# Banded attention: the value product turned round, two heads as column tiles of the PE array

## The chip, the cores and the metric

The kernel runs on one core of a Trainium2 chip. The metric is the device time of one execution in microseconds (us). Engines are named as in the profile: PE (TensorE, matrix products), PEld (its weight loads, which overlap the products), DVE (VectorE), ACT (ScalarE), POOL (GpSimd) and SP (SyncE, which here only issues DMAs).

## The reference

A banded attention feeds a top-1 mixture of experts, and that feeds a second one with fixed capacity. Only the attention part is touched:

```python
B, H, S, D = 4, 8, 768, 64            # n_global = 8, n_local = 96
scores = (q @ k.T) / sqrt(D)
keep = (pos_k < n_global) | ((rel >= 0) & (rel < n_local))
scores = where(keep, scores + slope[h] * -dist, -1e9)
a = exp(scores - max(scores)); a = a / (sum(a) + 1e-9)
out = a @ v                            # float32 throughout
x = moe2(moe(out))
```

## The kernel before

The 32 (batch, head) matrices are taken as 16 pairs of heads. A pair has six blocks of 128 queries (`QT` = 6); because the mask is a band, a block needs only its own 128 keys and a second tile of 128 keys (the 96 before it and the 32 first ones), so a block is `BAND` = 256 columns wide, and 128 in block 0. One step is one block for both heads of the pair. A loop body (`two_pairs`) is two pairs, so `STEPS2` = 12 steps, s = 0 to 11; the first body and the last stand outside the loop.

All order is written by hand, with semaphores, one program per engine. At step s:

- PE (`pe_banded`): `score(s+2)`, six fp32r products of 256 columns on half-height tiles (64 rows, one half for each head), two at a time; `turn_probs(s)`, four transposes of the exponentials into bank `ps_pT[:, 0]`; `value(s-1)`; and at s = 1, 3, 5, 7, 9, 11 `turn`, four transposes of q and k of a later pair. `value` multiplies, for each head, the turned exponentials as the stationary side (128 x 128) with 128 columns of v as the moving side: 64 of this head, and 64 more that the next write to the same bank overwrites or nobody reads. Its output has queries as partitions, in `ps_o`, one bank for three steps (a band of three steps, b = s // 3).
- DVE (`dve_banded`): `bias_scores(s+2)` (bias and row minimum), `keep_turned(s)` (copies the turned exponentials from PSUM to SBUF and signals `p_kept`), `low_qk` at even steps (low part of q and k after a turn), and `norm(b)` at s = 1, 4, 7, 10 (1/sum, then one product of 128x384 from `ps_o` into `x_sb`).
- ACT (`act_banded`): `exp(s)` for both heads, and `high_qk` at even steps (high part of the turned q and k).
- POOL makes the bias of the next pair. SP loads q, k and v two pairs ahead and stores `x_sb` when `normed` says a pair is done.

What sets the order around the change: `turn_probs(s)` waits for `exped` (ACT) and for `p_kept` of step s-1, since there is one bank for turned exponentials; `value(s)` waits for `p_kept` of step s, and where a band begins, for `normed` of the band that used the same `ps_o` bank; `score(s)` waits for `biased` of step s-2. After attention `pe_logits` waits for the last `normed` and transposes `x_sb` (L875), and multiplies by the gate weights (L902).

Of the kernel before, what the change touches and what calls it, by code (L numbers as in the profile page):

```python
# [57 lines left out]
def program(nc, q, k, v, n_global, n_local, wg1, wog, w11, w12, wg2, w21, w22, out):  # L58
# [8 lines left out]
    with ExitStack() as ctx:  # L67
# [6 lines left out]
        def sem(name):  # L74
            return ctx.enter_context(nc.semaphore(name))
# [10 lines left out]
        def at(name, offset, shape, dt=f32):  # L86
            return nc.alloc_sbuf_tensor_at(name, shape, dt, offset=base + offset)
# [49 lines left out]
        q_part = [at("q_high", starts[4], [P, 2, S], f32r), at("q_low", lows, [P, 2, S], f32r)]  # L137
        k_part = [at("k_high", starts[5], [P, 2, QT, KS], f32r), at("k_low", lows + 8 * S, [P, 2, QT, KS], f32r)]
        arena_p = at("arena_p", starts[6], [P, 6 * S])

        parts_p = [arena_p[:, 2 * S * a:2 * S * (a + 1)] for a in range(3)]
        SLOTS = 2
# [108 lines left out]
        p_turned = sem("p_turned")  # L251
        p_kept = sem("p_kept")
        valued = sem("valued")
        normed = sem("normed")
        x_stored = sem("x_stored")
        dest_copied = sem("dest_copied")
# [74 lines left out]
        def parts_of(i):  # L331

            return [(vn, 0)] if i == 0 else [(va, i - 1), (vn, i)]
# [83 lines left out]

        SCORE_BANKS = [ps_s[:, 0, :], ps_s[:, 1, :], ps_s[:, 2, :], ps_pT[:, 1, :]]
        STEPS2 = 2 * QT

        def turns_of(first, last_one):

            turns = {0: (0, 0), 1: (0, 1), 2: (0, 2)} if first else {1: (0, 2)}
            if not last_one:
                turns.update({3: (1, 0), 5: (1, 1), 7: (1, 2), 9: (2, 0), 11: (2, 1)})
            return turns
# [7 lines left out]
        def width(i):  # L434

            return P if i == 0 else BAND

        def pe_banded(pe):

            def turn(pair, nth, par, g):  # L440

                if g == 0:

                    pe.wait_ge(qk_in[par], nth * 64 + 64)
                if not (isinstance(pair, int) and pair == 0):

                    pe.wait_ge(qk_kept, pair * 3 + g)
                tiles = [(kn, t) for t in range(QT)] + [(qn, t) for t in range(QT)]
                for j, (src, t) in enumerate(tiles[4 * g:4 * g + 4]):
                    last = nc.tensor.transpose(turn_bank(pair, g)[:, j * P:(j + 1) * P], src[:, par, t, :], ident[:])  # L450
                last.then_inc(qk_turned, 1)

            def score(it, s):
                par, i = s // QT % 2, s % QT
                if i == 0:

                    pe.wait_ge(qk_kept, it * 6 + s // QT * 3 + 3)

                pe.wait_ge(biased, it * 24 + 2 * s - 2 + ATT0)
                a, w = KS * (i - 1) + GK if i else 0, width(i)  # L460
                for n, (qa, ka) in enumerate(TERMS):
                    for hh in range(2):
                        rows = slice(D * hh, D * hh + D)
                        band = k_part[ka][rows, par].rearrange("p t c -> p (t c)")[:, a:a + w]
                        last = nc.tensor.matmul(SCORE_BANKS[(2 * s + hh) % 4][:, 0:w], q_part[qa][rows, par, i * P:(i + 1) * P], band,  # L465
                                                start=(n == 0), stop=(n == len(TERMS) - 1))
                        if n == len(TERMS) - 1:
                            last.then_inc(scored, 1)

            def turn_probs(it, s):  # L470

                pe.wait_ge(exped, it * 24 + 2 * s + 2 + ATT0)

                pe.wait_ge(p_kept, it * 12 + s + ATT0)
                for hh in range(2):
                    for c in range(width(s % QT) // P):
                        at = hh * BAND + c * P
                        last = nc.tensor.transpose(ps_pT[:, 0, at:at + P], probs_b[:, s % STEPS_HELD, hh, c * P:(c + 1) * P], ident[:])  # L478
                last.then_inc(p_turned, 1)

            def value(it, s):
                par, i = s // QT, s % QT
                if i == 0:

                    pe.wait_ge(v_in[par], it * 96 + 96)
                if i % 3 == 0:

                    pe.wait_ge(normed, it * 4 + s // 3 - 1 + NORM0)

                pe.wait_ge(p_kept, it * 12 + s + 1 + ATT0)  # L490
                for hh in range(2):
                    at = i % 3 * P + hh * D
                    parts = parts_of(i)
                    for c, (tiles, t) in enumerate(parts):

                        a = t * P + D * hh
                        last = nc.tensor.matmul(ps_o[:, i // 3, at:at + P], probsT_b[:, s % STEPS_HELD, hh, c * P:(c + 1) * P],  # L497
                                                tiles[:, par, a:a + P], start=(c == 0), stop=(c == len(parts) - 1))
                    last.then_inc(valued, 1)

            def two_pairs(it, first, last_one):
                for s in range(STEPS2):
                    if s + AHEAD < STEPS2 or not last_one:
                        score(it, s + AHEAD)
                    turn_probs(it, s)
                    if s > 0:
                        value(it, s - 1)
                    elif not first:
                        value(it - 1, STEPS2 - 1)
                    if s in turns_of(first, last_one):  # L510

                        nth, g = turns_of(first, last_one)[s]
                        turn(it * 2 + nth + 1, it + (nth + 1) // 2, (nth + 1) % 2, g)
                if last_one:
                    value(it, STEPS2 - 1)

            for g in range(3):
                turn(0, 0, 0, g)
            for s in range(AHEAD):
                score(0, s)  # L520
            two_pairs(0, True, False)
            with pe.Fori(1, LAST) as it:
                two_pairs(it, False, False)
            two_pairs(LAST, False, True)


# [97 lines left out]
        def dve_banded(dve):  # L624
# [41 lines left out]
            def keep_turned(it, s):  # L666
                dve.wait_ge(p_turned, it * 12 + s + 1 + ATT0)

                dve.wait_ge(valued, it * 24 + 2 * (s - STEPS_HELD) + 2 + ATT0)
                w = width(s % QT)  # L670
                src = ps_pT[:, 0, :].rearrange("p (h c) -> p h c", h=2)
                nc.vector.tensor_copy(probsT_b[:, s % STEPS_HELD, :, 0:w], src[:, :, 0:w]).then_inc(p_kept, 1)  # L672

            def norm(it, b):

                s = sums_b[:, 6 * b:6 * b + 6]
                dve.wait_ge(valued, it * 24 + 6 * b + 6 + ATT0)
                nc.vector.tensor_scalar(s, s, 1e-9, None, ALU.add)
                dve.drain()  # L679
                nc.vector.reciprocal(s, s)  # L680
                dve.drain()
                o3 = ps_o[:, b % 2, 0:3 * P].rearrange("p (i c) -> p i c", c=D)
                dst = x_sb[:, bass.ds(it * 2 + b // 2, 1), 3 * (b % 2):3 * (b % 2) + 3, :].rearrange("p a i (h c) -> p (a i h) c", c=D)
                nc.vector.tensor_tensor(dst, o3, s.unsqueeze(2).to_broadcast([P, 6, D]), ALU.mult).then_inc(normed, 1)

            def two_pairs(it, first, last_one):
                for s in range(STEPS2):
                    if s + AHEAD < STEPS2 or not last_one:
                        bias_scores(it, s + AHEAD)
                    keep_turned(it, s)  # L690
                    if s in splits_of(first, last_one):
                        nth, g = splits_of(first, last_one)[s]
                        low_qk(it * 2 + nth + 1, (nth + 1) % 2, g)
                    if s % 3 == 1 and s > 3:
                        norm(it, s // 3 - 1)
                    elif s == 1 and not first:
                        norm(it - 1, 3)
                if last_one:
                    norm(it, 3)
# [50 lines left out]
        def act_banded(act):  # L750
# [18 lines left out]
            def exp(it, s):  # L769
                i, w = s % QT, width(s % QT)  # L770
                for hh in range(2):
# [3 lines left out]
                    if hh == 0:  # L775

                        act.wait_ge(p_turned, it * 12 + s + 1 - STEPS_HELD + ATT0)
                        if i % 3 == 0:
# [2 lines left out]
                    nc.scalar.activation(probs_b[:, s % STEPS_HELD, hh, 0:w], neg_b[:, s % STEPS_HELD, hh, 0:w], ACT.Exp, scale=-1.0,  # L781
                                         bias=min_s[:, slot:slot + 1], accum_out=sums_b[:, 2 * s + hh:2 * s + hh + 1]).then_inc(exped, 1)

            def two_pairs(it, first, last_one):
                for s in range(STEPS2):
                    exp(it, s)
                    if s in splits_of(first, last_one):
                        nth, g = splits_of(first, last_one)[s]
                        high_qk(it * 2 + nth + 1, (nth + 1) % 2, g)

            for g in range(3):
                high_qk(0, 0, g)
# [1389 lines left out]
```

## Time and profile before

| | before |
|---|---|
| median of 3 runs | 1070.39 us (1070.38 to 1073.24) |
| the profiled execution | 1070.77 us |
| its span, first to last instruction | 1068.9 us |
| PE busy | 951.0 us, 89% |
| DVE busy | 711.2 us, 67% |
| ACT busy | 415.3 us, 39% |

Attention runs from about 14 us to about 233 us, the logits follow, then the two expert stages. The profile's page gives busy shares over the whole span; the windows and the timeline give them for a stretch. Matmuls are pipelined: the length of a matmul record is a latency, and what a matmul costs in a stream is the distance from its start to the next start.

### The profile page before, as it was taken

The page shows a single profiled execution, that of the slowest core. Times are in us where ns is not written, and L with a number is a line of the kernel's source. Part 1 is how long each engine was busy: PE and PEld are TensorE (multiplying, and loading weights), DVE is VectorE, ACT ScalarE, POOL GpSimd, SP SyncE. Part 2 cuts the span into 40 slices and gives each one's busy share as a digit, 9 for nine tenths or more (in the row PEclk, how much of TensorE's full clock was granted, in tenths as well). Part 3 has the DMA queues.
Part 4 walks back from the last instruction along what each step waited for, and adds up shares of the span by engine and source line. Part 5 has one row for each costly group of instructions (what it writes and reads, how often), then busy time and mean ns, then how long its engine had stood idle before and what let it go on. Part 6 is the DMA issues. An engine that isn't in the chain of part 4 may idle for free.

```text
span 1068.9 us, 22001 instructions
## 1 busy us (share of the span) xinstructions
PE 951.0 (89%) x6298; PEld 807.4 (76%) x6301; DVE 711.2 (67%) x1887; ACT 415.3 (39%) x886; POOL 188.6 (18%) x247
## 2 busy tenths in 40 slices
PE   6999999998699999999999994444599999999994
PEld 4788888877388888888888883333388989898984
DVE  5788888868776869877787775655535554464521
ACT  3555555545552525525535251000033433342410
POOL 1222222400011111111111110000113123321211
PEclk8999999999699999999999997555599999999997
DMA  9566666424271425334443343000134444535100
GB/s 212 129 144 143 143 143 144 113 71 169 74 261 55 159 77 196 128 121 144 137 166 117 121 128 123 2 2 2 32 109 151 170 154 175 188 136 189 56 30 29
DMA packets 146567, 129.38 MB, mean 121 GB/s; under 512 B 102464, under 2 KB 114752, under 8 KB 146368
## 3 DMA queue, kind: packets, MB, share of 16 engines
q1 hardware_dynamic: 137696, 99.68, 30.8%
q0 software_dynamic: 8800, 28.84, 8.0%
q8 instruction: 33, 0.54, 0.2%
q14 instruction: 38, 0.31, 0.1%
HBM read 107.79 MB, written 20.71 MB: 120 GB/s over the span
## 4 chain that ended last, share of the span: by engine, by line
PE 74%; DVE 12%; issue 6%; DVEq 3%; SPq 2%; DMA 1%; ACT 1%; ACTq 0%; POOL 0%; POOLq 0%
PE ps_s L1207 14%; PE ps_o L1230 13%; PE ps_o L1572 8%; PE ps_s L1556 6%; PE ps_pT L1556 6%; PE ps_o L497 4%; PE ps_s L1572 4%; PE ps_pT L478 3%; PE ps_t L1733 3%; PE ps_s L465 3%; PE ps_pT L1218 2%; DVE arena_p L672 2%; DVE product L1417 1%; DVEq L679 1%; PE ps_t L1193 1%
## 5 line engine op out<-in xcount | busy, mean ns | idle before, releaser
L1230 PE MATMUL ps_o<-w_split_parts,hs 128*128 x696 | 169.4, 399 | 5.3 <-issue 5.3
L1207 PE MATMUL ps_s<-w_split_parts,xs 128*128 x696 | 165.5, 393 | 0.9 <-ACT xs L1299 0.9
L1230 PEld LDWEIGHTS ps_o<-w_split_parts,hs 128*128 128x128 f32 x696 | 130.5, 191 | 32.6 <-issue 5.6
L1417 DVE SCALAR_TENSOR_TENSOR product<-y_sb,wg_all 128x512 bf16<-128x512 f32 x224 | 145.8, 688 | 12.3 <-issue 6.9
L1207 PEld LDWEIGHTS ps_s<-w_split_parts,xs 128*128 128x128 f32 x696 | 128.5, 188 | 26.5 <-issue 1.2
L781 ACT ACTIVATE arena_p<-arena_p,min_s 128x256 f32<-128x256 f32 (+1 forms) x192 | 91.7, 484 | 12.1 <-DVE min_s L661 10.9
L1572 PE MATMUL ps_o<-w_split_parts,hs 128*128 128x512 f32 x384 | 94.4, 397 | 0.0
L1408 DVE TENSOR_TENSOR w_split_parts<-raw,w_split_parts 128x1024 f32 (+1 forms) x68 | 78.7, 1220 | 19.2 <-ACT w_split_parts L1318 17.8
L1572 PEld LDWEIGHTS ps_o<-w_split_parts,hs 128*128 128x128 f32 x384 | 70.2, 188 | 16.2 <-ACT hs L1606 2.9
L1652 DVE TENSOR_TENSOR w_split_parts<-raw,w_split_parts 128x1024 fp32r<-128x1024 f32 x56 | 68.7, 1226 | 19.2 <-ACT w_split_parts L1614 19.2
L1307 ACT ACTIVATE hs<-ps_pT 128x512 fp32r<-128x512 f32 x58 | 31.6, 596 | 112.8 <-PE ps_pT L1218 108.6
L661 DVE CUSTOM_DVE_ANT_0 arena_p<-ps_s,arena_b 128x256 f32<-128x256 f32 (+1 forms) x144 | 53.9, 391 | 28.6 <-PE ps_s L465 12.8
L1556 PE MATMUL ps_s<-xs,w_split_parts 128*128 128x384 f32 x384 | 71.2, 341 | 1.5 <-issue 1.5
L497 PE MATMUL ps_o<-vn,arena_p 128*128 128x128 f32 x384 | 71.6, 275 | 0.0
L1556 PEld LDWEIGHTS ps_s<-xs,w_split_parts 128*128 128x128 f32 x384 | 68.9, 192 | 2.8 <-issue 1.7
L1556 PE MATMUL ps_pT<-xs,w_split_parts 128*128 128x384 f32 x384 | 69.2, 334 | 0.0
L1642 DVE SCALAR_TENSOR_TENSOR hs<-ps_s,hs 128x384 fp32r<-128x384 f32 x32 | 17.7, 553 | 76.8 <-ACT hs L1606 76.8
L1599 ACT ACTIVATE xs<-ps_t 128x512 fp32r<-128x512 f32 x22 | 13.2, 598 | 141.9 <-PE ps_t L1543 141.7
L1556 PEld LDWEIGHTS ps_pT<-xs,w_split_parts 128*128 128x128 f32 x384 | 66.8, 188 | 0.0
L1318 ACT ACTIVATE w_split_parts<-raw 128x1024 f32 (+1 forms) x64 | 62.5, 1056 | 8.7 <-issue 8.7
L478 PE MATMUL ps_pT<-ident,arena_p 128*128 128x128 f32 x352 | 59.6, 288 | 5.8 <-DVE arena_p L672 5.3
L1606 ACT ACTIVATE hs<-ps_s 128x384 fp32r<-128x384 f32 x32 | 15.8, 492 | 119.8 <-PE ps_s L1556 119.8
(303 smaller groups left out, 1729.8 us busy)
## 6 DMA issues: line engine op xcount, KB each, us to landing
raw<-in_moe_w SPq DMA_DIRECT2D x32, 2048.0 KB, 9.1
y_rows<-y_sb POOLq DMA_DIRECT2D x31, 256.0 KB, 2.3
kn<-in_k SPq DMA_DIRECT2D x32, 192.0 KB, 3.5
qn<-in_q SPq DMA_DIRECT2D x32, 192.0 KB, 3.5
vn<-in_v SPq DMA_DIRECT2D x32, 192.0 KB, 2.9
x_rows<-arena_x SPq DMA_DIRECT2D x96, 64.0 KB, 1.6
va<-in_v SPq DMA_DIRECT2D x32, 120.0 KB, 2.7
wg_rows<-in_moe_w_gate SPq DMA_DIRECT2D x1, 2048.0 KB, 8.2
```

What stands on the lines that cost most here:

```text
L478: last = nc.tensor.transpose(ps_pT[:, 0, at:at + P], probs_b[:, s % STEPS_HELD, hh, c * P:(c + 1) * P], ident[:])
L497: last = nc.tensor.matmul(ps_o[:, i // 3, at:at + P], probsT_b[:, s % STEPS_HELD, hh, c * P:(c + 1) * P], tiles[:, par, a:a + P], start=(c ...
L661: nc.vector.tensor_tensor_reduce(out=neg_b[:, s % STEPS_HELD, hh, 0:w], in0=SCORE_BANKS[(2 * s + hh) % 4][:, 0:w], in1=bias[:, par, hh, a: ...
L781: nc.scalar.activation(probs_b[:, s % STEPS_HELD, hh, 0:w], neg_b[:, s % STEPS_HELD, hh, 0:w], ACT.Exp, scale=-1.0, bias=min_s[:, slot:slo ...
L1207: last = nc.tensor.matmul(ps_s[:, f, :], xs[:, a, c * P:(c + 1) * P], weights(par, w, cols), start=(n == 0), stop=(n == len(passes) - 1))
L1230: last = nc.tensor.matmul(ps_o[:, 0, :], hs[:, a, c * P:(c + 1) * P], weights(par, 2 + w, slice(c * DM, (c + 1) * DM)), start=(n == 0), st ...
L1318: nc.scalar.activation(weights(par, 2 * kind, cols), raw[:, kind, cols], ACT.Copy).then_inc(hi_done, 1)
L1408: low = nc.vector.tensor_tensor(weights(par, 2 * kind + 1, cols), raw[:, kind, cols], as_f32(weights(par, 2 * kind, cols)), ALU.subtract)
L1417: nc.vector.scalar_tensor_tensor(product[:, e % 2, :], y_sb[:], 1.0, wg_all[:, e, :], ALU.mult, ALU.mult, accum_out=log_now[:, e:e + 1])
L1556: last = nc.tensor.matmul(HID_BANKS[f % 4], ws[:, par, w, at:at + P], xs2[:, a, c, :], start=(n == 0), stop=(n == len(passes) - 1))
L1572: last = nc.tensor.matmul(OUT_BANKS[j], hs2[:, a, c, j * P:(j + 1) * P], ws[:, par, 2 + w, f * DM:(f + 1) * DM], start=(half == 0 and n == ...
L1652: low = nc.vector.tensor_tensor(ws[:, 1 - par, 2 * kind + 1, cols], raw[:, kind, cols], as_f32(ws[:, 1 - par, 2 * kind, cols]), ALU.subtract)
```

## The change

In `value` the sides are swapped: v (128 keys x 64 columns of one head) is stationary, and the turned exponentials (128 queries) are moving. Head 0 writes partitions 0 to 63 of `ps_o` and head 1 partitions 64 to 127; the loops are ordered key tile outside, head inside. The output is now transposed (head and channel as partitions). So after each band of three steps ACT copies the 128x384 block to a new SBUF tile `o_cols` (`copy_cols`, signal `o_copied`), PE transposes its three 128x128 blocks back into the same bank (`turn_back`, signal `o_turned`), and `norm` reads the bank as before, one step later (s = 2, 5, 8, 11). In four of twelve steps (`KEPT_BY_ACT`) ACT makes the copy of the turned exponentials in place of DVE.

```diff
+        o_cols = at("o_cols", 4 * sum(sizes), [P, 3 * P])
+        o_copied = sem("o_copied")
+        o_turned = sem("o_turned")
+        KEPT_BY_ACT = (2, 4, 8, 10)
...
# pe_banded, value
-                for hh in range(2):
-                    at = i % 3 * P + hh * D
-                    parts = parts_of(i)
-                    for c, (tiles, t) in enumerate(parts):
-                        a = t * P + D * hh
-                        last = nc.tensor.matmul(ps_o[:, i // 3, at:at + P], probsT_b[:, s % STEPS_HELD, hh, c * P:(c + 1) * P],
-                                                tiles[:, par, a:a + P], start=(c == 0), stop=(c == len(parts) - 1))
-                    last.then_inc(valued, 1)
+                parts, at = parts_of(i), i % 3 * P
+                for c, (tiles, t) in enumerate(parts):
+                    for hh in range(2):
+                        a, end = t * P + D * hh, c == len(parts) - 1
+                        last = nc.tensor.matmul(ps_o[hh * D:hh * D + D, i // 3, at:at + P], tiles[:, par, a:a + D],
+                                                probsT_b[:, s % STEPS_HELD, hh, c * P:(c + 1) * P], start=(c == 0), stop=end)
+                        if end:
+                            last.then_inc(valued, 1)
+            def turn_back(it, b):
+                pe.wait_ge(o_copied, it * 4 + b + 1)
+                for i in range(3):
+                    last = nc.tensor.transpose(ps_o[:, b % 2, i * P:(i + 1) * P], o_cols[:, i * P:(i + 1) * P], ident[:])
+                last.then_inc(o_turned, 1)
...
# pe_banded, two_pairs, after value and before turn
+                    if s % 3 == 1 and s > 1:
+                        turn_back(it, s // 3 - 1)
+                    elif s == 1 and not first:
+                        turn_back(it - 1, 3)
...
# dve_banded, norm
-                dve.wait_ge(valued, it * 24 + 6 * b + 6 + ATT0)
+                dve.wait_ge(o_copied, it * 4 + b + 1)
                 nc.vector.tensor_scalar(s, s, 1e-9, None, ALU.add)
                 dve.drain()
                 nc.vector.reciprocal(s, s)
                 dve.drain()
+                dve.wait_ge(o_turned, it * 4 + b + 1)
...
# dve_banded, two_pairs
-                    keep_turned(it, s)
+                    if s not in KEPT_BY_ACT:
+                        keep_turned(it, s)
-                    if s % 3 == 1 and s > 3:
+                    if s % 3 == 2 and s > 2:
                         norm(it, s // 3 - 1)
...
# act_banded
+            def keep_turned(it, s):
+                act.wait_ge(p_turned, it * 12 + s + 1 + ATT0)
+                act.wait_ge(valued, it * 24 + 2 * (s - STEPS_HELD) + 2 + ATT0)
+                w = width(s % QT)
+                src = ps_pT[:, 0, :].rearrange("p (h c) -> p h c", h=2)
+                nc.scalar.activation(probsT_b[:, s % STEPS_HELD, :, 0:w], src[:, :, 0:w], ACT.Copy).then_inc(p_kept, 1)
+            def copy_cols(it, b):
+                act.wait_ge(valued, it * 24 + 6 * b + 6 + ATT0)
+                if not (isinstance(it, int) and it == 0 and b == 0):
+                    act.wait_ge(o_turned, it * 4 + b)
+                nc.scalar.activation(o_cols[:], ps_o[:, b % 2, 0:3 * P], ACT.Copy).then_inc(o_copied, 1)
                 for s in range(STEPS2):
                     exp(it, s)
+                    if s - 1 in KEPT_BY_ACT:
+                        keep_turned(it, s - 1)
+                    if s % 3 == 1 and s > 1:
+                        copy_cols(it, s // 3 - 1)
+                    elif s == 1 and not first:
+                        copy_cols(it - 1, 3)
```

## Rows read from the trace of the kernel before

**Rows 1.** The page: busy time, share and instructions by engine
```profile
PE 951.0 (89%) x6298; PEld 807.4 (76%) x6301; DVE 711.2 (67%) x1887; ACT 415.3 (39%) x886; POOL 188.6 (18%) x247
```

**Rows 2.** Busy time by window, one pair (start:end, length, then engines)
```profile
core 0: us, PE busy (x) PEld busy (x) DVE busy (x) ACT busy (x) POOL busy (x), PEclk, DMA share, GB/s
103.82:117.08 13.26, 12.89 (x116) 11.15 (x116) 11.39 (x43) 7.83 (x30) 3.29 (x3) 1.00 0.63 143
```

**Rows 3.** Waits from 34 to 233 us: total us, times, longest
```profile
PEld ps_pT L478 <- DVE arena_p L672: 9.7, 24, 0.6
SPq L1991 <- PE ps_o L497: 57.1, 14, 7.4
```

**Rows 4.** Timeline of PE, a plain step (start, length, count); two stretches
```profile
105.83 0.39 PE L465 MATMUL ps_s<-k_high,q_high 64*128 64x256 f32 x2
106.39 0.66 PE L478 MATMUL ps_pT<-ident,arena_p 128*128 128x128 f32 x4
106.88 0.39 PE L497 MATMUL ps_o<-va,arena_p 128*128 128x128 f32 x2
107.55 0.39 PE L497 MATMUL ps_o<-vn,arena_p 128*128 128x128 f32 x2
...
107.86 0.38 PE L465 MATMUL ps_s<-k_high,q_high 64*128 64x256 f32 x1
107.87 0.38 PE L465 MATMUL ps_pT<-k_high,q_high 64*128 64x256 f32 x1
```

**Rows 5.** Groups by line and shape, 34 to 233 us, and the value product's sources
```profile
L497 PE MATMUL ps_o<-vn,arena_p 128*128 128x128 f32 x368 | 68.7, 275 | 0.0
L478 PE MATMUL ps_pT<-ident,arena_p 128*128 128x128 f32 x331 | 55.8, 287 | 5.8 <-DVE arena_p L672 5.3
L497 PEld LDWEIGHTS ps_o<-vn,arena_p 128*128 128x128 f32 x368 | 54.6, 192 | 0.0
```

**Rows 6.** Timeline around the 32-column product L902 (a column tile, 128*32), after attention
```profile
239.72 0.60 PE L875 MATMUL ps_o<-ident,arena_x 128*128 128x128 f32 x4
240.07 1.18 PE L902 MATMUL ps_pT<-lxs,wgs 128*32 128x256 f32 x8
...
241.09 0.60 PE L875 MATMUL ps_o<-ident,arena_x 128*128 128x128 f32 x4
```

**Rows 7.** The instructions of line 902 (ns: min/median/max, first and last start in us)
```profile
L902 PEld LDWEIGHTS ps_pT<-lxs,wgs x96: 106/108/112, 238.3 to 265.1; 128*32 128x32 f32 x96
L902 PE MATMUL ps_pT<-lxs,wgs x96: 276/279/362, 238.3 to 265.2; 128*32 128x256 f32 x96
```

**Rows 8.** Timeline of DVE: one band's norm, and the copy of turned exponentials
```profile
105.95 0.16 DVE L678 TENSOR_SCALAR sums<-sums 128x6 f32<-128x6 f32 x1
107.06 0.41 DVE L661 CUSTOM_DVE_ANT_0 arena_p<-ps_s,arena_b 128x256 f32<-128x256 f32 x1
107.74 0.69 DVE L672 COPY arena_p<-ps_pT 128x512 f32<-128x512 f32 x1
108.35 0.68 DVE L645 SCALAR_TENSOR_TENSOR q_low<-ps_t,q_high 128x512 fp32r<-128x512 f32 x1
```

**Rows 9.** Timeline of ACT after a turn
```profile
105.94 0.60 ACT L766 ACTIVATE q_high<-ps_t 128x512 fp32r<-128x512 f32 x1 [1.64 <-PE ps_t L450]
106.43 0.50 ACT L781 ACTIVATE arena_p<-arena_p,min_s 128x256 f32<-128x256 f32 x1
107.33 0.19 ACT L781 ACTIVATION_READ_ACCUMULATOR arena_p<-arena_p,min_s 128x1 f32 x1
```

**Rows 10.** An ACT read of 128x384 from PSUM in a later stage (ns, as rows 7)
```profile
L1606 ACT ACTIVATE hs<-ps_s x32: 492/492/493, 781.2 to 1042.5; 128x384 fp32r<-128x384 f32 x32
```

**Rows 11.** Timeline of the end of attention
```profile
232.20 0.39 PE L497 MATMUL ps_o<-vn,arena_p 128*128 128x128 f32 x2
232.62 0.17 DVE L678 TENSOR_SCALAR sums<-sums 128x6 f32<-128x6 f32 x1 [1.25 <-PE ps_o L497]
```

**Rows 12.** Timeline of the first steps: PE waits in the first pairs
```profile
30.34 0.66 PE L450 MATMUL ps_t<-ident,kn 128*128 128x128 f32 x4 [2.18 <-DMA qn<-in_q]
```

More of the change, by code:

```diff
@@ L139, in program @@
         arena_p = at("arena_p", starts[6], [P, 6 * S])
+        o_cols = at("o_cols", 4 * sum(sizes), [P, 3 * P])
+        assert 4 * (sum(sizes) + 3 * P) <= WSPLIT // 2
         parts_p = [arena_p[:, 2 * S * a:2 * S * (a + 1)] for a in range(3)]
@@ L515, in two_pairs @@
                     value(it, STEPS2 - 1)
+                    turn_back(it, 3)
             for g in range(3):
@@ L693, in two_pairs @@
                         low_qk(it * 2 + nth + 1, (nth + 1) % 2, g)
-                    if s % 3 == 1 and s > 3:
+                    if s % 3 == 2 and s > 2:
                         norm(it, s // 3 - 1)
-                    elif s == 1 and not first:
+                    elif s == 2 and not first:
                         norm(it - 1, 3)
@@ L789, in two_pairs @@
                         high_qk(it * 2 + nth + 1, (nth + 1) % 2, g)
+                if last_one:
+                    copy_cols(it, 3)
             for g in range(3):
```

## The prediction

> **What bounds the kernel now.** The page gives PE as the busiest engine over the whole span [rows 1], but the change lies in one stage, so I read that stage: attention, about 14 to 233 us. Cut by pair of heads, a window in the middle lasts 13.26 us, at the full granted clock (1.00), with PE busy 12.89, DVE 11.39 and ACT 7.83 [rows 2]; the next two pairs take 13.32 and 13.30. Then the waits: from 34 to 233 us the only stall of size on PE is `turn_probs` waiting for DVE's copy, 9.7 us in 24 waits, 0.6 to 0.7 us a pair on the weight-load side [rows 3]; of the 13.3 us of a pair less 12.9 busy I count 0.45 as lost to it. So PE is the bound, with DVE close behind, and the timeline shows what a PE step is made of. A plain step runs from 105.83 to 107.86, 2.03 us: scores, four transposes from 106.39, and eight value passes from 106.88 to 107.55 plus 0.11, one every 0.112 us [rows 4]. Eight, since each of the four fp32 products of a step leaves two matmul records, while a transpose leaves one [rows 5]. A step with a `turn` is 0.44 longer, block 0 has four value passes.
>
> I call 0.112 us a slot. A value record of 128 fp32 columns lasts 275 ns, an L902 record of 256 columns lasts 279 [rows 5, 7], so a fp32 pass of 128 columns streams about as long as 256 columns of the other type; the slot is the streaming, and turning the operands round (still 128 moving columns) does not shorten it. Any gain must come from two heads running at once.
>
> **Value product.** Two half-tile score products start at 107.86 and 107.87, so two tiles can run side by side [rows 4]; but those are halves of the rows, each with data of its own partitions. Column halves are not in this trace. Bounds: nothing overlaps (8 slots, as now) or everything does (4). The order is head 0 twice, head 1 twice; records start in order, and the two passes of one head use one tile, so head 1's first pass can start with head 0's second: starts at 0, 1, 1, 2, 2, 3, 3, 4, which is 5 slots for 8 passes, and 3 for 4 in block 0. I take this, as the nearest row shows two tiles together. Per pair: 5 x 3 + 1 = 16 slots, 1.78 us. Weight loads: 192 ns for 128 columns and 108 for 32 [rows 5, 7] make 136 for 64 by a straight line, so two of them fit where one large one and its slot fit now.
>
> **Turning back.** Two bands a pair, three transposes each, 6 slots: +0.67 us a pair on PE. `turn_back(b)` waits for `o_copied`; behind it on PE stand `turn`, the next scores and so everything. ACT's copy of 128x384 should take 0.49 us [rows 10]. It can start when the band's last value pass is done, and between that and `turn_back` PE has scores, transposes and another value product, some 1.6 us: hidden, with 1 us to spare; without that cover it would cost 0.7 us twice a pair.
>
> **Seams between tile shapes.** From full tiles to score tiles, the last value pass starts at 107.66 and the next weights only at 107.86, instead of being loaded ahead; the first product thus comes 0.2 us later than in a seamless stream. The change adds seams: full to column tile in every step (6 a pair), and column tile to full where `turn` or `turn_back` follows `value` (4 a pair); value to score existed. The nearest row for column tiles is L902 (128*32): its first record starts at 240.07, right after the last of four L875 (239.72 + 0.60 less its length 0.27 is 240.05), and eight of them end so that L875 follows at 241.09, 1.04 us for nine starts of 0.112 to 0.116 [rows 6]. The first is long (the 362 ns maximum against 279 [rows 7]) because it waits its turn. No loss at either seam. Bounds 0 to 0.2 us each, 0 to 2.0 a pair; I take 0, as L902 is the nearer shape.
>
> On this the Trainium skill speaks against the change: "TensorEngine Tiling (Array Packing)", section "Key Properties", says that a change of tiling mode, unlike a change of tile, drains TensorE. By that rule ten seams would cost 2.0 us a pair and the kernel would lose; the rows agree for the row tiles and not for L902. That is a rival below.
>
> **DVE and ACT.** DVE loses two of six copies a pair, 0.61 us each start to start (107.74 to 108.35), keeps the norm, 1.1 us (105.95 to 107.06), and moves it a step later, out of the step in which DVE also makes the low part of k [rows 8]. Its busy time falls from 11.39 to 10.0 us a pair [rows 2]. The copy that holds PE today comes behind that low part and the norm, so about half of the 0.45 us stall should go. The norm now waits for `o_copied` and `o_turned`; behind it stands `bias_scores` of the next step, but both signals come from the PE step before, so it should not wait. ACT gains two copies of turned exponentials and two column copies, about 2 x 0.5 + 2 x 0.45 = 1.9 us on 7.83. Its tightest spot: after a turn, `high_qk` at 105.94, then `exp(3)` until 107.42 [rows 9], then the new copy until 108.0; PE wants it at 108.15 once value is three slots shorter. Close, hidden. Cost of the rest: 0 to 0.3 us a pair. SP: its stores follow the norm one step later; it waits 4.1 us a pair for the values today (57.1 in 14), so it has cover [rows 3].
>
> **The sum.** 1.78 - 0.67 + 0.22 = 1.33 us a pair. The first pair waits for DMA and start-up instead (2.18 us for q at 30.34 [rows 12]), so I count 15 pairs: 20.0 us. At the end the last norm stands on a longer path: three slots shorter, plus ACT's copy 0.49 and its signals 0.2, plus transposes 0.5, while the two small operations on the sums (0.5 us from 232.62 [rows 11]) go beside them: +0.4 to +0.8, take 0.6. The span falls by 19.4: 1070.8 - 19.4 = 1051.4 for the profiled execution. That one lies 0.4 above the median, so **1051**. Everything after attention runs the same instructions, shifted.
>
> **Rivals.**
> Side by side fails: both heads still go one after the other (fp32's two passes, or both streams reading the same 128 partitions). For it: no row here has column halves at work. Against it: row halves do run together, and fp32 passes ask for columns at half the pace of the others. Then PE has 12.9 + 0.67 = 13.6 us plus a rest of stall, 13.7 a pair against 13.3: +6 over 15 pairs, +0.6 at the end, 1077 (1073 to 1082). This is the case on the slower side.
> Seams drain: at 0.2 us each, ten a pair take 2.0 against the gain of 1.33, +10 and 1081; at 0.1 each it still saves, 1066. It decides against the change from 0.13 us a seam.
> Copies become the bound: ACT's copy of turned exponentials stands behind `exp` and comes 0.2 to 0.4 late twice a pair, or DVE's idle gaps stay. The saving shrinks to 0.3 to 0.7 us a pair: 1060 to 1066. The skill's page on tiling, section "PSUM Bottleneck", warns that copies out of PSUM don't get faster with the tiles; the rows have DVE at 86% of a pair, which is why the case counts.
>
> **Chances.** Side by side with free seams and covered copies 0.60: 1042 (all stalls gone, 4.5 slots) to 1060. Copies bound 0.11. Seams 0.15: 1058 to 1083, a third of it within the bound of no change and a third above. No overlap 0.14, slower. A measurement of this kernel tells about 0.3% (3.2 us) from no change. Faster 0.74, same 0.07, slower 0.19. The range that leaves out less than 2 in 10 is 1043 to 1077.
>
> **What would show it.** Right: the value passes of two heads start together in pairs, a step's value takes about 0.56 us from first start to next operation, a pair 11.8 to 12.2 us, the DVE wait of `turn_probs` halves. Wrong: value passes all 0.112 apart (no overlap); the first value weights start after the last transpose has run out, with a gap of 0.1 to 0.2 (seams); new waits of `turn_probs` or `value` on an ACT copy, or of `turn_back` on `o_cols` (copies bound). If the pair takes 12 us and the kernel still gains little, the step on what follows attention was wrong.

## The result and the profile after

The changed kernel takes 1067.66 us (median of 20 runs) against 1072.21 us (20 runs of before, taken beside it): a ratio of 0.9955, 95% interval 0.994 to 0.997. It is faster by 0.45%, about 4.5 us, where 19.4 us were forecast. The profiled execution has a span of 1064.5 us against 1068.9.

The page of the changed kernel, busy times by engine, answers to [rows 1]; windows over two successive pairs of heads answer to [rows 2] (from one `turn` of q to the next):

```profile
PE 944.0 (89%) x6394; PEld 772.3 (73%) x6397; DVE 691.9 (65%) x1855; ACT 443.8 (42%) x950; POOL 187.8 (18%) x247
```

```profile
core 0: us, PE busy (x) PEld busy (x) DVE busy (x) ACT busy (x) POOL busy (x), PEclk, DMA share, GB/s
102.53:115.12 12.59, 12.49 (x123) 8.97 (x122) 10.17 (x40) 9.55 (x33) 3.30 (x3) 1.00 0.73 148
115.12:128.03 12.91, 12.55 (x123) 8.96 (x122) 10.28 (x40) 9.64 (x33) 3.29 (x3) 1.00 0.73 154
```

A pair takes 12.75 us on average, 0.54 less than the 13.29 of before; 1.33 less was forecast. PE is busy 12.5 of it, hardly less than the 12.89 of before.

The timeline of PE, one step and the start of its turn, answers to [rows 4]:

```profile
105.34 0.66 PE L483 MATMUL ps_pT<-ident,arena_p 128*128 128x128 f32 x4
105.93 0.44 PE L501 MATMUL ps_o<-arena_p,va 128*64 128x128 f32 x4
106.19 0.39 PE L501 MATMUL ps_o<-arena_p,vn 128*64 128x128 f32 x4
106.52 0.44 PE L455 MATMUL ps_t<-ident,kn 128*128 128x128 f32 x2
```

and its weight loads (the bracket is idle time before, and what ended it):

```profile
105.92 0.20 PEld L501 LDWEIGHTS ps_o<-arena_p,va 128*64 128x64 f32 x4 [0.17 <-issue]
106.51 0.42 PEld L455 LDWEIGHTS ps_t<-ident,kn 128*128 128x128 f32 x4 [0.17 <-issue]
```

Two things are to be seen. The four passes of one key tile take 0.26 us from first start to the next four, where four in a row took 0.45: the heads run side by side. And the first weights of the value product, like the first after it, come only 0.17 us after the ones before have ended; in [rows 4] the value products followed the transposes without a gap. The list of waits, 34 to 230 us, shows how often (us in total, times, longest):

```profile
PEld ps_o L501 <- issue: 15.1, 90, 0.2
PEld ps_o L510 <- issue: 5.1, 30, 0.2
PEld ps_t L455 <- issue: 4.6, 27, 0.2
PEld ps_pT L483 <- DVE arena_p L689: 6.1, 19, 0.6
```

The first three lines are new; the last answers to [rows 3], 9.7 before, so the wait for VectorE's copy has become smaller but is not gone.

After attention, PE starts the logits later after the last norm than before. The product that ends the last norm on DVE, and PE's first instruction of the logits, before and then after:

```profile
233.13 0.56 DVE L684 TENSOR_TENSOR arena_x<-ps_o,sums 128x384 f32<-128x384 f32 x1
234.90 0.66 PE L875 MATMUL ps_t<-ident,arena_x 128*128 128x128 f32 x2 [2.31 <-issue]
```

```profile
225.97 0.56 DVE L702 TENSOR_TENSOR arena_x<-ps_o,sums 128x384 f32<-128x384 f32 x1 [0.17 <-PE ps_o L510]
229.44 0.45 PE L917 MATMUL ps_t<-ident,arena_x 128*128 128x128 f32 x1 [3.50 <-issue]
```

The norm's product starts 7.2 us earlier than before; the logits begin only 5.5 us earlier, the first expert product (288.6 and 283.3) 5.3, and the span ends 4.4 earlier.

### The profile page after: what moved, and what is told of

Same layout as the page of the kernel before. It is cut to its first block, busy times and chain, and to the rows that moved or that the text cites. A ratio compares the mean times of both kernels' runs of the same rounds, so it can differ in the third digit from the quotient of the medians.

```text
span 1064.5 us, 22298 instructions
## 1 busy us (share of the span) xinstructions
PE 944.0 (89%) x6394; PEld 772.3 (73%) x6397; DVE 691.9 (65%) x1855; ACT 443.8 (42%) x950; POOL 187.8 (18%) x247
## 4 chain that ended last, share of the span: by engine, by line
PE 78%; DVE 9%; issue 5%; SPq 2%; DVEq 2%; ACT 1%; DMA 1%; ACTq 0%; POOL 0%; POOLq 0%
PE ps_o L1272 14%; PE ps_s L1249 14%; PE ps_o L1614 8%; PE ps_s L1598 6%; PE ps_pT L1598 6%; PE ps_s L1614 4%; PE ps_pT L483 4%; PE ps_o L501 4%; PE ps_s L470 3%; PE ps_t L1775 3%; PE ps_pT L1260 2%; PE ps_t L455 1%; PE ps_o L510 1%; PE ps_t L1235 1%; DVE arena_p L689 1%
## 5 line engine op out<-in xcount | busy, mean ns | idle before, releaser
L1656 ACT ACTIVATE w_split_parts<-raw 128x1024 fp32r<-128x1024 f32 x56 | 59.1, 1055 | 0.0
```

What stands on the lines that cost most here:

```text
L1656: nc.scalar.activation(ws[:, 1 - par, 2 * kind, cols], raw[:, kind, cols], ACT.Copy).then_inc(hi_done, 1)
```

## The experiments

Theory A: TensorE sets the pace, and the gain of the overlap is spent at the seams between tile shapes. Theory B: the copies on VectorE and ScalarE set the pace. Each run below is read by its time and by the length of a pair in its trace, which the stages behind attention do not disturb.

**The copies alone.** The kernel before with this edit:

```diff
-                    keep_turned(it, s)
+                    if s not in KEPT_BY_ACT:               # (2, 4, 8, 10), on VectorE
+                        keep_turned(it, s)
...
+                    if s - 1 in KEPT_BY_ACT:               # on ScalarE, after exp(it, s)
+                        keep_turned(it, s - 1)
```

> The kernel before, with only the four copies of turned exponentials per body moved to ScalarE; the value product stays as it was. Theory A (TensorE sets the pace; the change lost its gain at the seams between tile shapes): a pair loses at most its 0.45 us of stall, so 1 to 6 us faster than before. Theory B (the copies on VectorE and ScalarE set the pace): most of the measured gain comes from this part, 5 us or more, and the value product gives nothing.

Measured: 1062.59 us, ratio to before 0.9928 (0.9904 to 0.9951), more than the whole change. The window of one pair:

```profile
104.31:117.08 12.77, 12.77 (x116) 11.15 (x115) 10.26 (x40) 8.67 (x31) 3.30 (x3) 1.00 0.65 148
```

PE has no idle time left, in a pair that is 0.52 us shorter. The copies on VectorE held PE for 0.52 us a pair, and in this kernel the moved copies take all of it away. The gain in time, about 7.7 us by the ratio, is more than the 6 us at most of theory A, which had the stall at 0.45, and is the number that theory B asked for. What speaks for A here is the other reading: with the copies moved, PE is busy all the time.

**The value product without the copies.** The changed kernel with `KEPT_BY_ACT = ()`.

> The changed kernel with all copies of turned exponentials back on VectorE: the value product and the turning back alone. If the two parts of the change add up (copies -8 us, as the run with them alone showed), the value product alone gives +3 to +6 us against before, about 1075, with pairs of 13.3 us or more. If the value product does free TensorE and only the seams hide it, TensorE now waits for VectorE: pairs still 13.2 to 13.5 us, but with over 0.5 us of a pair in waits for the copy.

Measured: 1077.24 us, ratio to before 1.0033 (1.0012 to 1.0055). Two pairs:

```profile
109.88:123.07 13.19, 12.49 (x123) 8.96 (x121) 11.19 (x42) 8.59 (x31) 3.30 (x3) 1.00 0.67 140
123.07:136.58 13.51, 12.62 (x123) 8.96 (x121) 11.39 (x42) 8.67 (x31) 3.30 (x3) 1.00 0.69 147
```

The swap alone makes the kernel slower. Both alternatives of the expectation came true: the time is 3.5 us up, and PE's own work is down, to 12.55 us a pair, with 0.8 us of waits that take it back. So with all copies on VectorE it is these that set the pace, as in theory B. The two parts of the change add up within the intervals: +0.33% and -0.72% give -0.39%, and both together gave -0.45%.

**The swap without overlap, with and without seams.** Two edits of the changed kernel. In both each product starts its own sum and head 1 overwrites head 0, so part of the output is left out; what follows attention then runs on other numbers, so only the attention stage is compared, and the total times can't be held against the expected ones.

```diff
# full_tile_swap
-    matmul(ps_o[hh * D:hh * D + D, i // 3, at:at + P], tiles[:, par, a:a + D], ..., start=(c == 0), stop=end)
+    matmul(ps_o[:, i // 3, at:at + P], tiles[:, par, t * P:t * P + P], ..., start=True, stop=True)
# one_column_tile
+    matmul(ps_o[0:D, i // 3, at:at + P], tiles[:, par, a:a + D], ..., start=True, stop=True)
```

> The changed kernel, with v of both heads (128 columns) as the stationary side and output on all partitions: the same swap, but with full tiles, so neither overlap nor seams (head 1 overwrites head 0, sums over the key tiles are dropped). Theory A: against the run with one column tile it loses ten seams a pair at 0.15 to 0.17 us, 22 to 26 us faster than that one, about 1072. If seams are free as the prediction had it: the same time as that one within 3 us.

> The changed kernel, with both heads written to partitions 0 to 63, so both use the same column tile and nothing can run side by side; each product starts its own sum (head 1 overwrites head 0, sums over the key tiles are dropped). Seams are the same as in the changed kernel. Theory A: 8 slots in place of about 5 in a full step, 3.3 x 5 + 1 = 17 slots or 1.9 us a pair: 27 to 31 us slower than the changed kernel, about 1096. Theory B: much of that is hidden behind the copies, 5 to 15 us slower.

Measured: 1080.97 us for the full tiles; 1355.89 us with one column tile, nearly all of it behind attention. The pairs, full tiles and then one column tile:

```profile
107.70:121.10 13.40, 13.40 (x122) 11.76 (x121) 10.49 (x40) 9.58 (x33) 3.30 (x3) 1.00 0.62 142
```

```profile
100.93:115.71 14.78, 14.78 (x123) 11.34 (x122) 10.38 (x40) 9.64 (x33) 3.29 (x3) 1.00 0.56 132
```

In both PE is busy throughout, so the differences are PE's own. Between one column tile and the changed kernel lie 2.03 us a pair, where theory A said 1.9 and theory B much less. From the copies alone to the full-tile swap it is 13.40 - 12.77 = 0.63 us, the turning back (0.67 forecast). From full tiles to column tiles it is 14.78 - 13.40 = 1.38 us for ten seams: 0.138 us each. The timelines of PE, full tiles and then one column tile, show where it goes:

```profile
110.81 0.65 PE L483 MATMUL ps_pT<-ident,arena_p 128*128 128x128 f32 x4
111.30 0.61 PE L501 MATMUL ps_o<-arena_p,va 128*128 128x128 f32 x4
```

```profile
109.47 0.66 PE L483 MATMUL ps_pT<-ident,arena_p 128*128 128x128 f32 x4
110.06 0.65 PE L501 MATMUL ps_o<-arena_p,va 128*64 128x128 f32 x4
```

From the first transpose to the first value pass it is 0.49 us with full tiles and 0.59 with column tiles, and the four passes on va last 0.04 us longer: 0.14 us at one seam. From one column tile to the changed kernel's busy 12.52 it is 14.78 - 12.52 = 2.26 us: the overlap, 20 slots of 0.112 where 22 would be all and 16 were forecast. So once some of the copies are on ScalarE theory A holds, PE sets the pace, and its three prices are measured one by one.

**What a seam depends on.** The kernel before with one more small product ahead of each value product, into unused columns, of 128, 64 or 32 stationary columns, first with fp32 and then with fp32r operands:

```diff
+                nc.tensor.matmul(ps_o[0:M, i // 3, 448:512], ident[:, 0:M], ident[:, 0:64], start=True, stop=True)
# or, fp32r:
+                qs = q_part[0][:, (s + 3) // QT % 2]
+                nc.tensor.matmul(ps_o[0:M, i // 3, 448:512], qs[:, 0:M], qs[:, 0:64], start=True, stop=True)
```

> The kernel before, with one extra small product (identity times 64 columns, into unused columns of the output bank) ahead of each value product, on a full tile: the control for the next three. Two fp32 passes, no change of tile shape. 190 of them at 0.11 to 0.2 us on TensorE: 15 to 35 us slower than before.

> The same extra product with 64 stationary columns, output on partitions 0 to 63: two more changes of tile shape in each step. Seams that cost 0.15 us each: 0.3 us a step more than the control, some 55 us. Free seams: within 5 us of the control.

> The same with 32 stationary columns, the shape of the product whose seams showed nothing in the trace of before. If a 32-column tile really has free seams: within 5 us of the full-tile control. If it costs like 64 columns: some 55 us more, and what made the seams of that product free lies in something else (its type).

> The kernel before with the small extra product, now with fp32r operands (one pass) on a full tile: the control for the next. A pair takes 13.3 to 13.9 us.

> The same fp32r product with 32 stationary columns: the shape and the type of the gate product that showed no seam. If the type decides: within 0.2 us a pair of its control. If the seam is the same as with fp32: 1.2 to 1.4 us a pair more than its control, and the free seam at the gate product has another reason.

> The small fp32r product with 64 stationary columns, the width of the changed value product. If the type decides and not the width: a pair within 0.1 us of the fp32r control's 13.50. If 64 columns are a tile of their own with any type: 1.2 to 1.4 us more.

Measured (one run each): fp32 1083.2, 1106.0 and 1102.2 us for 128, 64 and 32 columns; fp32r 1077.0, 1075.2 and 1073.6. The windows of one pair, fp32 with 128, 64 and 32 columns, each from its own run:

```profile
110.01:124.11 14.10, 14.10 (x128) 12.49 (x127) 11.40 (x42) 7.70 (x29) 3.29 (x3) 1.00 0.59 134
```

```profile
103.09:118.56 15.47, 15.47 (x129) 12.46 (x128) 11.43 (x42) 7.70 (x29) 3.30 (x3) 1.00 0.55 126
```

```profile
102.27:117.58 15.31, 15.31 (x128) 12.15 (x127) 11.41 (x42) 7.70 (x29) 3.29 (x3) 1.00 0.55 128
```

and fp32r with 128, 32 and 64 columns:

```profile
109.41:122.91 13.50, 13.50 (x122) 11.82 (x121) 11.31 (x44) 7.78 (x29) 3.30 (x3) 1.00 0.60 140
```

```profile
107.06:120.54 13.48, 13.48 (x123) 11.80 (x121) 11.30 (x44) 7.79 (x29) 3.30 (x3) 1.00 0.62 141
```

```profile
107.11:120.59 13.48, 13.47 (x122) 11.79 (x121) 11.30 (x44) 7.79 (x29) 3.29 (x3) 1.00 0.63 142
```

With fp32 the twelve extra seams of a pair cost 1.37 us (64 columns) and 1.21 us (32), 0.10 to 0.11 each. With fp32r they cost nothing, with 32 columns and with 64. The width does not decide, the type does. An fp32 product makes two passes here and an fp32r product one, and these runs do not tell the type from the number of passes. Nor does this hold for the half-height tiles of the scores, which are fp32r too: in [rows 4] the first score product starts 0.20 us after the last value pass, where passes in a stream are 0.11 apart. The expected times for fp32 were too high (15 to 35 us and 55 us more; measured 11 for the full tile and 23 and 19 more), since they counted 190 extra products, and attention has 96 steps.

**The gate product as fp32**, in the kernel before, to see the same at the very place that the prediction rested on:

```diff
-    matmul(ps_pT[0:4 * E, g % 2, 0:2 * P], wgs[:, c, :], lxs[:, g % 2, a, c, :], ...)
+    matmul(ps_pT[0:4 * E, g % 2, 0:2 * P], as_f32(wgs[:, c, :]), as_f32(lxs[:, g % 2, a, c, :]), ...)
```

> The kernel before, with the gate product of the logits stage (32 columns) read as fp32 in place of fp32r, so in two passes. If the type decides, its first weights now start 0.1 to 0.2 us late after the full-tile transposes and those after it too, in each of the 12 groups; if not, they are loaded ahead as before. The stage gets longer by the second pass in any case.

Measured: 1099.7 us, the stage longer by its second pass. Its weight loads:

```profile
241.59 0.42 PEld L875 LDWEIGHTS ps_t<-ident,arena_x 128*128 128x128 f32 x4 [0.41 <-issue]
...
242.62 3.16 PEld L902 LDWEIGHTS ps_pT<-lxs,wgs 128*32 128x32 f32 x16 [0.17 <-issue]
```

The same product now has a gap at both of its seams. The weight loads of the kernel before, at the place of [rows 6], have none:

```profile
240.05 0.92 PEld L902 LDWEIGHTS ps_pT<-lxs,wgs 128*32 128x32 f32 x8
240.98 0.48 PEld L875 LDWEIGHTS ps_o<-ident,arena_x 128*128 128x128 f32 x4
```

**The loops the other way round**: both key tiles of head 0, then both of head 1, in the changed kernel.

> The changed kernel with the loops of the value product the other way round: both key tiles of head 0, then both of head 1. If overlap needs neighbouring passes of different tiles, only the middle of a step overlaps: about 7 slots in place of 4 or 5, 2 to 3 slots x 5 steps = 1.1 to 1.7 us a pair more, pairs of 13.9 to 14.4 us. If TensorE can start a product of the other tile ahead of order: pairs stay at 12.75.

Measured: 1070.88 us (one run), and two pairs as in the changed kernel:

```profile
105.59:118.19 12.60, 12.51 (x122) 8.98 (x121) 10.18 (x40) 9.57 (x33) 3.29 (x3) 1.00 0.70 148
118.19:131.10 12.91, 12.57 (x123) 8.99 (x122) 10.27 (x40) 9.64 (x33) 3.29 (x3) 1.00 0.73 154
```

In program order a step is now va, vn for head 0 and va, vn for head 1, yet the timeline reads:

```profile
113.60 0.45 PE L501 MATMUL ps_o<-arena_p,va 128*64 128x128 f32 x4
113.87 0.39 PE L501 MATMUL ps_o<-arena_p,vn 128*64 128x128 f32 x4
```

The four passes on va, two of each head, still come first. Head 1's passes on va start before head 0's passes on vn, which stand ahead of them in the program. (The records don't name the head; a head has only two passes on va in a step, so four are those of both.) The kernel before has its loops in this same order, with full tiles, and there the trace keeps it: [rows 4] has two passes on va at 106.88 and the last two, on vn, at 107.55. The order of the loops is without effect on the pair.

**Fewer seams.** The changed kernel with `turn_back` and `turn` placed between `turn_probs` and `value` (six added seams a pair in place of ten):

```diff
                     turn_probs(it, s)
-                    value(it, s - 1)
                     turn_back(...)
                     turn(...)
+                    value(it, s - 1)
```

> The changed kernel, with the turning back and the turn of q and k placed ahead of the value product, next to the transposes that are full tiles too: four of ten added seams a pair go. Theory A: 0.6 us a pair, 8 to 10 us faster than the changed kernel, about 1058, less what an earlier wait for the column copy costs. Theory B, or free seams: no gain, 0 to 5 us slower by the earlier waits.

Measured: 1064.54 us, ratio to before 0.9946 (0.9926 to 0.9965), pairs of 12.45. PE's busy time falls by the expected four seams, from 12.52 to 11.95 us, 0.14 us each, but half of it comes back as waits for VectorE's copy:

```profile
102.57:114.85 12.28, 11.94 (x122) 9.03 (x121) 10.20 (x40) 9.57 (x33) 3.30 (x3) 1.00 0.77 152
114.85:127.47 12.62, 11.95 (x123) 9.03 (x122) 10.29 (x40) 9.65 (x34) 3.29 (x3) 1.00 0.76 156
```

The 8 to 10 us of theory A did not come: in time the kernel can't be told from the changed one, as the intervals of the two ratios overlap (0.9926 to 0.9965 and 0.994 to 0.997). PE's busy time confirms the price of the seams; the time of the whole kernel does not show it.

**And fewer waits.** The same with `KEPT_BY_ACT = (0, 2, 4, 6, 8, 10)`, beside the copies alone once more:

> The changed kernel with turning back and turns ahead of the value product, and in addition the two narrow copies of a body (steps 0 and 6) on ScalarE. The run with the full tiles first had pairs of 12.45 us with some 0.5 us of waits for VectorE's copy; without seams and waits TensorE's own work would be 12.0. If VectorE's queue makes the waits: pairs of 12.1 to 12.3 us, 2 to 4 us faster than that run, about 1061. If ScalarE is now as late as VectorE was: 12.4 to 12.6 and no gain.

> The copies alone once more, beside the best form with column tiles. By the sums so far (pairs of 12.77 us, but no longer way from the last value product to the logits) it stays about 8 us faster than before, at 0.992 to 0.994 of its time, and within 2 us of the form with full tiles first.

```profile
104.02:116.21 12.19, 11.94 (x123) 9.08 (x121) 10.19 (x41) 9.96 (x35) 3.29 (x3) 1.00 0.78 159
116.21:128.34 12.13, 11.92 (x122) 8.95 (x121) 9.71 (x37) 9.84 (x35) 3.29 (x3) 1.00 0.78 158
```

Measured: 1060.3 us, ratio to before 0.9888 (0.9865 to 0.991), against 1064.31 us and 0.9929 (0.9906 to 0.9953) for the copies alone. Pairs of 12.16 us with 0.23 of waits. This form beats both kernels. It also beats the copies alone, by 0.4%: on the same chip all five of its runs (1057.58 to 1060.60) lie below all six of theirs (1061.19 to 1067.28), though the intervals of the two ratios just touch.

**Values of two steps at once**, last in every second step, with copies, turning back and norm moved to fit: three added seams a pair.

```diff
                     turn_probs(it, s)
+                    # turn_back and turn here
+                    if s % 2 == 1:
+                        value(it, s - 2)
+                        value(it, s - 1)
```

> The changed kernel with the value products of two steps done together, last in every second step, and turns and turning back ahead of them: three added seams a pair in place of ten. Seams at 0.15 us: 1.05 us a pair less than the changed kernel on TensorE, 10 to 15 us faster, about 1054, unless the copies now set the pace. Free seams: no gain.

Measured: 1095.92 us, ratio 1.0208 (1.0173 to 1.0244), the largest miss of the runs. Two pairs, and waits from 60 to 190 us (us in total, times, longest):

```profile
101.77:117.19 15.42, 12.13 (x120) 9.04 (x121) 10.40 (x40) 9.53 (x33) 3.29 (x3) 1.00 0.62 127
117.19:131.66 14.47, 12.17 (x121) 9.05 (x121) 10.34 (x40) 9.53 (x33) 3.29 (x3) 1.00 0.65 131
```

```profile
PEld ps_pT L484 <- ACT arena_p L815: 16.3, 18, 1.3
PEld ps_pT L484 <- DVE arena_p L692: 10.2, 17, 0.7
```

PE's busy time is down by 0.4 us a pair, less than the 1.0 of seven seams, and its waits are up to 2.3 to 3.3 us. In the even steps no value product stands between one `turn_probs` and the next, and both use one bank. The value product was the cover under which the copy of the turned exponentials ran; without it PE waits for a copy in about two steps of three (35 times in some 53 steps). That this is the cause is read from the order of the program and from these waits; no further run tested it.

## Why the prediction was wrong

Its direction was right and its size was four times too large. The measured 1067.66 us lies inside the range of 1043 to 1077, but by another sum than the one forecast. Per pair, forecast against measured (the stall from the copies alone, the last waits as what is left of 12.75 above PE's busy 12.52):

| step | forecast | measured |
|---|---|---|
| overlap of two heads | -1.78 | -2.26 |
| turning back | +0.67 | +0.63 |
| seams, ten a pair | 0 | +1.38 |
| stall on VectorE's copy removed | -0.22 | -0.52 |
| waits that are there again | 0 | +0.23 |
| sum | -1.33 | -0.54 |

- **The seams** are the step that failed. It took 0 out of 0 to 0.2, "as L902 is the nearer shape". L902 was nearer in shape but not in type: it is fp32r, the value product fp32, and the type is what decides. The measured 0.138 us is just above the 0.13 from which the rival "seams drain" let it decide against the change. The rule of the Trainium skill ("TensorEngine Tiling (Array Packing)", "Key Properties": a change of mode drains TensorE) spoke for that rival; for fp32 the runs agree with it, with 0.10 to 0.14 us a seam, and for fp32r products of 32 and 64 columns they show no cost.
- **The overlap** was rightly foreseen, against the rival that it would fail, but sized at 16 slots from an order in which passes start one after the other. They don't wait for that order: 20 slots, 0.48 us a pair more than forecast. This error partly hid the other: overlap, turning back and seams together are -0.25 us a pair, where -1.11 was forecast, and with 16 slots they would have been +0.23.
- **The stall.** Half of 0.45 us was to go with two of six copies. With the copies alone all of it goes, 0.52; in the changed kernel PE has less work of its own, and 0.23 us of waits for the same copies are back (6.1 us in 19 waits where 9.7 in 24 were). The net, 0.29, is close to the forecast 0.22. The term given the least room in the forecast is nevertheless the one that pays: a pair of the changed kernel, 12.75 us, is no shorter than one with the copies alone, 12.77.
- **ACT's work** was hidden as forecast: from 34 to 230 us PE waits for one of its copies once, 0.9 us for the last column copy.
- **The end.** From the last value pass to the last norm's product it takes 1.20 us after and 0.54 before, close to the forecast +0.6. What was not in the forecast comes behind it: from that product to the first product of the logits it is 1.8 us before and with the copies alone, 1.1 to 2.5 in the other kernels without turning back, and 3.0 to 3.5 in all kernels with it. So the end costs 2.4 us in place of 0.6. This is where the swap alone loses: of its 3.5 us against before, 0.9 are in the pairs and some 2.4 here. PE's wait there is idle time that no semaphore explains, and DVE and ACT have one of 2.4 and 2.0 us at the same place. Instruction queues move data in it (three transfers from 232 to 236 us before, five from 225 to 230 us after), so the loading of code may be what PE waits for; no run tested it.
- **In the sum:** 15 pairs at 0.54 are 8.1 us; by the last norm's product 7.2 are there, by the logits 5.5, and in one profiled execution each another 1.1 us gets lost behind that, which is within what such executions differ.
- **What stays open.** In the best form (full tiles first, six copies on ScalarE) the pairs promise 15 x 1.13 = 17 us, and 12 are measured; the end explains some 2. Part of the rest goes with TensorE's granted clock in the first pairs. The windows from 14 to 48 us, before, changed kernel and best form (the third number from the end is the mean granted clock):

```profile
14.00:48.00 34.00, 29.20 (x239) 24.79 (x240) 23.61 (x88) 17.17 (x64) 8.47 (x8) 0.92 0.72 175
14.00:48.00 34.00, 30.49 (x255) 21.91 (x255) 21.75 (x86) 20.85 (x73) 8.44 (x8) 0.85 0.69 168
14.00:48.00 34.00, 29.70 (x208) 21.90 (x209) 17.56 (x70) 17.66 (x61) 4.99 (x5) 0.65 0.66 154
```

These are single executions, and other kernels without the swap vary too (0.80 to 0.95). But over whole executions, as a mean of all of them, the clock of the best form is 0.919 against 0.925 of before and 0.925 of the copies alone, all on one chip; the swap alone has 0.921 against 0.924. So a lower clock with column tiles may be a further cost that the forecast had at nothing. What brings it about was not tested.

## What to carry to other kernels

Before two parts of a change are priced together, price them apart: here a shift of copies between two engines earned more than the rewrite of a product beside it. A proxy for the cost of switching tile shapes on TensorE must share the operand type with the product in question, not only the shape, and where seams cost, put all full-tile work of a step together. Work that seems to be in the way may be the cover of a copy: check what is late next before it is moved out.

## What the runs showed of the hardware

- A seam between a full and a column tile costs 0.10 to 0.14 us with fp32 products and nothing measurable with fp32r of the same shape, though the profile labels both 128*32 (or both 128*64). Whether two fp32r products in different column tiles would run side by side was not tried.
- Two fp32 products in different column tiles run beside each other: the eight passes of a step take little more than four slots, 20 of 22 possible slots saved a pair. Passes of the second head can start ahead of ones of the first that stand before them. The Trainium skill, "TensorE: Matmul & The Clock Gate", section "The mechanism", has matmuls start and end in strict program order; here the starts in the trace do not follow it between column tiles (head 1's passes on va are in the group that starts at 113.60, head 0's, which stand ahead of them, in the one at 113.87), and the pair time of 12.75 us for either order of the loops fits that. The measurement decides.
